# ScalarE copies the fourth quarter of h behind the next unit's copy of its first product, in the last stage

**Trace summary.** One profiled execution on the slowest core, in us unless ns is written; L12 is line 12 of the kernel. 1 busy time (PEld: TensorE's weight loads), 2 busy tenths in 40 slices (PEclk: granted clock), 3 DMA queues, 4 the chain that ended last, 5 costly groups with the idle time before them and its releaser, 6 DMA issues.

```text
span 673.9 us, 13069 instructions
## 1 busy us (share of the span) xinstructions
PE 651.8 (97%) x4864; PEld 542.4 (80%) x4864; DVE 460.1 (68%) x820; ACT 318.9 (47%) x504; POOL 174.6 (26%) x210
## 2 busy tenths in 40 slices
PE   4999989999999999999999999999999999999998
PEld 3778865788997999988888888888888888888886
DVE  4778867877666656798899873378889516888500
ACT  4445442556544555564455453345456424445311
POOL 7411222476675375405300012100000220000000
DMA  8999964767675587713601115121101111110011
GB/s 301 410 328 341 344 232 175 262 233 265 199 245 166 180 298 248 234 41 119 214 32 63 62 48 188 47 64 62 63 32 63 59 67 52 44 63 32 0 63 62
DMA packets 32505, 101.07 MB, mean 150 GB/s; under 512 B 6012, under 2 KB 6156, under 8 KB 32336
## 3 DMA queue, kind: packets, MB, share of 16 engines
q1 hardware_dynamic: 26288, 87.12, 37.6%
q0 software_dynamic: 6176, 13.41, 5.7%
HBM read 87.11 MB, written 16.80 MB: 154 GB/s over the span
## 4 chain that ended last, share of the span: by engine, by line
PE 89%; DVE 4%; DMA 2%; issue 2%; ACT 1%; another core or an unknown queue 1%; SPq 1%; DVEq 0%; ACTq 0%
PE ps_c L1620 9%; PE ps_c L1622 9%; PE ps_c L1621 8%; PE ps_b L1622 5%; PE ps_b L1620 5%; PE ps_b L1621 5%; PE ps_s L1490 4%; PE ps_h L1620 4%; PE ps_h L1622 4%; PE ps_h L1621 4%; PE ps_o L1505 4%; PE ps_y L1620 3%; PE ps_y L1621 3%; PE ps_y L1622 3%; PE ps_f L1622 2%; PE ps_f L1620 2%
## 5 line engine op out<-in xcount | busy, mean ns | idle before, releaser
L1215 DVE TENSOR_TENSOR w_lo<-raw,w_hi 128x1024 fp32r<-128x1024 f32 x64 | 79.5, 1254 | 42.1 <-ACT w_hi L837 33.7
L837 ACT ACTIVATE w_hi<-raw 128x1024 fp32r<-128x1024 f32 x64 | 67.8, 1060 | 47.6 <-PE ps_y L1622 26.2
L1238 DVE TENSOR_TENSOR u_lo<-u_f,u_hi 128x1792 fp32r<-128x1792 f32 x27 | 54.6, 2023 | 50.3 <-ACT u_hi L826 50.3
L1620 PE MATMUL ps_c<-c_hi,u_lo 128*128 128x512 f32 x216 | 85.2, 394 | 0.6
L1622 PE MATMUL ps_c<-c_hi,u_hi 128*128 128x512 f32 x216 | 84.2, 390 | 0.0
L1621 PE MATMUL ps_c<-c_lo,u_hi 128*128 128x512 f32 x216 | 84.2, 390 | 0.0
L1620 PE MATMUL ps_h<-x_hi,w_lo 128*128 128x256 f32 (+1 forms) x256 | 71.5, 279 | 1.7 <-DVE w_lo L1215 0.9
L1622 PE MATMUL ps_h<-x_hi,w_hi 128*128 128x256 f32 (+1 forms) x256 | 71.9, 281 | 0.0
L1621 PE MATMUL ps_h<-x_lo,w_hi 128*128 128x256 f32 (+1 forms) x256 | 71.9, 281 | 0.0
L777 POOL DMA_INDIRECT out<-f_out,order x16 | 17.6, 1100 | 207.5 <-ACT f_out L792 206.9
L792 ACT ACTIVATE f_u<-ps_c 128x512 f32<-128x512 f32 x58 | 34.6, 597 | 69.8 <-PE ps_c L1622 67.5
(11 more groups left out here) (240 smaller groups left out, 1504.3 us busy)
## 6 DMA issues: line engine op xcount, KB each, us to landing
raw<-wpack SPq DMA_DIRECT2D x64, 512.0 KB
u_f<-wunit SPq DMA_DIRECT2D x27, 512.0 KB, 3.3
v_sb<-vW SPq DMA_DIRECT2D x32, 390.0 KB, 5.3
k_sb<-kT SPq DMA_DIRECT2D x32, 250.0 KB, 4.9
q_sb<-qT SPq DMA_DIRECT2D x16, 384.0 KB, 6.0
x_dram<-x_buf SPq DMA_DIRECT2D x4, 1536.0 KB, 10.2
f_in<-x_dram SPq DMA_DIRECT2D x1, 2048.0 KB, 9.0
out<-f_out SPq DMA_DIRECT2D x8, 256.0 KB, 2.0
```

Source lines behind the costliest of these rows:

```text
L837: act.activation(w_hi[c % RING][:, :], raw[:, c % RAW, :], ACT.Copy).then_inc(s_whi, 1)
L1215: dve.tensor_tensor(w_lo[c % RING][:, :], raw[:, c % RAW, :], w_hi[c % RING][:, :].bitcast(F32), ALU.subtract).then_inc(s_wlo, 1)
L1238: dve.tensor_tensor(u_lo[n % UBUF][:, 1:8, :], u_f[n % UBUF][:, 1:8, :], u_hi[n % 2][:, :, :].bitcast(F32), ALU.subtract).then_inc(s_ulo, 1)
L1620: pe.matmul(out_, a_lo, b_hi, start=first, stop=False, skip_group_check=goes_on)
```

**Timings so far.**

| what | value |
|---|---|
| time, median of 3 runs (lowest to highest) | 672.6 us (672.38 to 673.28) |
| span of the profiled execution (no time of its own is listed beside it) | 673.9 us |
| PE busy, share of the span | 651.8 us, 97% |
| PEld busy | 542.4 us, 80% |
| VectorE busy | 460.1 us, 68% |
| ScalarE busy | 318.9 us, 47% |
| mean granted TensorE clock | 1.000 |
| share of PE in the chain that ended last | 89% |

**Computes.**

```python
def _moe2_ref(x, w1, w2, w3, w_out):          # x 3072x512, w1..w3 512x768, w_out 768x512
    h = np.maximum(np.maximum(x @ w1, x @ w2), x @ w3)
    return (h @ w_out).astype(np.float32)
```

**Patch.** ScalarE's eviction of quarter 21 of unit u (u = 0, 3, 6 of each group, nine in all) is no longer issued at the end of unit u but inside unit u+1, behind `copy_p1` and ahead of `copy_u2`. The order of the three instructions goes from `opened(u)`, `unit_high(u+2)`, `copy_p1(u+1)` to `unit_high(u+2)`, `copy_p1(u+1)`, `opened(u)`. Nothing else moves. The data, the waits and the other engines' programs are as before.

```diff
+            def opened(g, u):
+
+                n = g * UNITS + u
+                act.wait_ge(s_prod, n * 7 + 7)
+                act_copy(h_part(h_f, u, 1, 0), ps_c[u % 2][:, :]).then_inc(s_m21, 1)
+
             def unit(g, u):
                 n, s = g * UNITS + u, u % 2
                 closed = u >= 1 and (u - 1) % NMAT == NMAT - 1
                 if 0 < n < NG * UNITS - 1:
                     unit_high(n + 1)
                 copy_p1(n, s)
+                if u % NMAT == 1:
+                    opened(g, u - 1)
                 copy_u2(n, s)
                 if closed:
                     h_high_11(n - 1)
...
-            def opened(g, u):
-
-                n = g * UNITS + u
-                if u % NMAT == 0:
-                    act.wait_ge(s_prod, n * 7 + 7)
-                    act_copy(h_part(h_f, u, 1, 0), ps_c[u % 2][:, :]).then_inc(s_m21, 1)
...
                     unit(g, u)
                     if g == 0 and 1 <= u <= FB2:
                         out_high(u - 1)
-                    opened(g, u)
```

**After the run.** The edit hardly moved the run time (-0.44%).

The kernel with the change took 670.28 us in the median of 13 runs, the kernel before 673.33 us in 13 runs. The ratio is 0.9956 (95% interval 0.9944 to 0.9968), so the change saves 3.0 us, with 2.2 to 3.8 us inside the interval. The span of the profiled execution is 671.2 us, against 673.9 us. In the experiments some executions ran in a slower state of the chip (granted clock 0.975 to 0.985, about 2% longer); the ratios leave them out, the medians do not.

The account below looks back on a forecast made before the run. The prediction took TensorE to bound the last stage. Nine units at 0.34 us gave 3.1 us, lowered to 2.9 us for first units of the group, hence 669.7 us, between 669.0 and 671.2.

Parts of the forecast that it names:

- The cause: Last stage: ScalarE's copy to f_p, late behind the eviction, makes TensorE's weight loads wait nine times, 4.2 us in all.
- The size: Nine units after an eviction go from 9.86 to 9.52 us, 0.34 us each, 3.1 us by unit lengths.
- The moved work: Eviction lies at about 2.19 to 2.79 us of the unit, in ScalarE's 1.81 us idle before f_u, delaying nothing.
- The way to slower: Moved eviction delays the copy to f_u past the fourth product: up to 0.15 us in nine units, gain lost, 673.9 us.
- A small deduction: Sum of 3.1 us lowered to 2.9 us for first units of the group, whose lengths were not compared.
- One step: Last stage: TensorE runs without other waits for ScalarE, so all of the 3.1 us lies on the path.

**Why the prediction was right.**

**The cause.** The prediction said that TensorE's third product of a unit waits for ScalarE's copy of the first product to f_p, and that this copy came late behind the eviction. That is what the runs show. In nine units ScalarE did an eviction of another unit's bank first; the copy was then ready 2.67 us after the unit's start, and the unit lasted 9.86 us. Moved behind the copy, the eviction leaves it ready at 2.19 us and the unit at 9.52 us. Nine times 0.34 us is 3.06 us. Measured were 3.0 us (ratio 0.9956, interval 0.9944 to 0.9968; medians 670.28 and 673.33 us). This is shown by a kernel in which the eviction stands behind the high halves (the rounding into `u_hi`) yet still ahead of the copy: it took 0.9994 of the time before (0.9978 to 1.0011), and its unit 9.86 us. So the earlier start of the high halves, which that kernel keeps, gives nothing that can be measured.

**The size was read from unit lengths, and rightly.** The trace said that weight loads waited 4.2 us in all, nine times. The prediction did not take that for the price but the difference of two unit lengths, 0.34 us instead of 0.47 us. In kernels that delayed the copy by 0.48, 0.52 and 0.92 us (by the eviction, one or two further copies ahead of it) the unit was 0.34, 0.38 and 0.78 us longer, each time 0.14 us less than the delay. That about this much of the wait is hidden behind matmuls in flight can be read from the kernel before:

```profile
466.53 0.19 PEld L1622 LDWEIGHTS ps_c<-c_hi,u_hi 128*128 128x128 f32 x1
...
466.75 0.39 PE L1622 MATMUL ps_c<-c_hi,u_hi 128*128 128x512 f32 x1
...
469.22 0.19 PEld L1620 LDWEIGHTS ps_c<-c_hi,u_lo 128*128 128x128 f32 x1 [0.46 <-ACT f_p L792]
```

In step, a weight load starts 0.22 us ahead of its matmul (466.53, 466.75), so it can wait a little before the matmul is late. The Trainium skill, "TensorE: Matmul & The Clock Gate", section "Step-by-step: what each phase is for", says that weight loads are pulled ahead of matmuls in flight while matmuls keep their order; the trace agrees, by the 0.22 us just read.

**The moved work cost nothing.** The prediction placed the eviction in the 1.81 us that ScalarE idled ahead of its next copy, to f_u. It took 0.59 us there and left 1.47 us idle. The Trainium skill, "ScalarE: Activation LUTs", section "What ACT_TABLE_LOAD costs", gives for an instruction with immediate scale and bias 186 ns and 0.833 ns for each element of a row, by which this copy of 512 elements would take an estimated 612 ns, and an overlap of 93 ns between neighbours. The trace has 587 to 599 ns for the eviction and an overlap of about 0.11 us (0.60 us long, the next start 0.49 us later). It is this overlap that makes an instruction of 0.60 us ahead of another a delay of 0.49 us.

**The way to slower did not come about.** The prediction feared that the moved eviction would delay the copy to f_u. That copy started 4.14 us after the unit's start, once the third product was done, as in ordinary units (469.62 after 465.48, and 460.10 after 455.96), so nothing was delayed behind the eviction.

**A small deduction was needless.** The prediction took the gain down from 3.1 to 2.9 us for first units of the group, whose lengths it had not compared. The first of a group's units that follow an eviction is its second. In the second group that unit lasted 9.86 us before (437.60 to 447.46) and 9.52 us after (436.92 to 446.44), like the others. The predicted 669.7 us is 0.6 us under the measured 670.28 because its starting point, 672.6 us of three runs, was 0.7 us under the later median.

**One step was wrong, without weight for the sum.** The prediction said that TensorE had no other waits for ScalarE in the stage. It has three: in the third unit the copy to f_p behind high halves that wait for a load of weights, which is often late (1.66 us in the profile after), and the copy behind the high halves in the first units of the second and third group (0.5 us of waiting loads each, listed as "issue", 0.8 us of time together). The two of 0.5 us are in the profiles of both kernels and leave the difference alone. The late load reaches TensorE in the profile after and not in the one of before; that it meets both kernels in most runs is likely and not shown run by run, and where it does it should take up to 0.34 us of the gain, an estimate below the uncertainty of the measured 3.0 us. With that load issued ahead of the larger one, the kernel before took 0.9985 of its time and the changed kernel 0.9942, again 0.9957 between them. With the copy to f_p ahead of the high halves in all units, all three waits were gone from the profile, and the kernel took 668.6 us, 0.9923 of the time before.

**What to carry to other kernels.**

On an engine that runs in order, ask for each instruction that another engine waits for what stands ahead of it and whether that has to: here an engine busy 47% of the time held up one busy 97%. Read the price of such a wait from the distance between two repetitions of the loop body with and without it, not from the idle time of the weight loads, which is larger by what runs ahead (4.2 us of waiting against 3.06 us here). And when one wait goes, look at what else stands ahead of the same instruction: putting the needed copy first of all was worth a further 2.2 us (0.9 to 3.6), beside the change's 3.0 us.

**What the runs showed of the hardware.**

The slack of the copy to f_p is 0.14 us and sharp: delays of 0.48, 0.52 and 0.92 us cost 0.34, 0.38 and 0.78 us. TensorE's pause of a third of a microsecond does not show as idle time of PE: its list of waits before had no entry for f_p at all, and even one of 1.66 us showed as 1.37 us. With two further copies ahead of f_p, a pause of 0.78 us a unit, the list had 16 entries with 10.0 us.

A load of 512 KB of weights, issued at 314.38 us behind one of 1536 KB, held its reader until 322.66 us, 8.3 us, while in the kernel before the median of such loads was 3.3 us. Issued ahead of the larger load, it landed after 3.3 us. A profile of one execution can miss a wait that others have: in that of before it did not reach TensorE, yet putting the load first saved 1.0 us (0.1 to 2.0) over the runs.
